# Gathering expert tiles four ahead, and handing them on behind the store

**Profile.** How to read it: one execution, slowest core, us unless ns; L and a number is a source line. 1 busy time by engine, 2 the same in 40 slices (tenths; PEclk the granted TensorE clock), 3 DMA queues, 4 the chain that set the end, 5 groups by cost and what they waited for, 6 DMA issues and landing times.

```text
span 1003.1 us, 18634 instructions
## 1 busy us (share of the span) xinstructions
PE 853.4 (85%) x6641; PEld 784.2 (78%) x6642; DVE 660.3 (66%) x1066; ACT 442.9 (44%) x817; POOL 507.0 (51%) x884
## 2 busy tenths in 40 slices
PE   0558897888989999999999998588889979798985
PEld 0446786778878898888898988588889869787884
DVE  5969897979789999999776561682222425247721
ACT  5776736555555655665334431331111414136411
POOL 1295987899988798989840000032212222223312
PEclk9768999989999999999999999779999989898988
DMA  9300243332423424133111103344111141416211
GB/s 299 95 19 29 78 123 84 95 108 82 116 77 92 100 71 125 56 101 82 46 39 60 40 27 136 136 159 164 40 31 41 39 157 37 154 46 243 73 32 40
DMA packets 41810, 89.53 MB, mean 89 GB/s; under 512 B 6248, under 2 KB 23664, under 8 KB 40416
## 3 DMA queue, kind: packets, MB, share of 16 engines
q1 hardware_dynamic: 37632, 76.04, 24.8%
q0 software_dynamic: 4096, 12.40, 3.8%
HBM read 69.55 MB, written 17.69 MB: 87 GB/s over the span
## 4 chain that ended last, share of the span: by engine, by line
PE 40%; DVE 23%; issue 12%; DMA 11%; ACT 7%; POOL 3%; SPq 1%; DVEq 1%; POOLq 1%; ACTq 0%
DMA g_in<-x_scratch,rows_in 9%; PE mm L1686 7%; PE mm L1690 6%; PE mm L1687 6%; PE yu L1686 3%; PE sc L1743 3%; PE yu L1687 3%; PE yu L1690 2%; POOL out_rows L2133 2%; DVE l_im L1136 2%; DVE l_re L1135 2%; DVE h_sb L1155 2%; PE yu L1784 2%; PE yu L1764 2%; DVE g_o L1538 2%
## 5 line engine op out<-in xcount | busy, mean ns | idle before, releaser
L1686 PE MATMUL mm<-up_hi,x_hi 128*128 128x384 f32 x432 | 158.1, 366 | 28.9 <-DVE h_sb L1155 15.4
L1687 PE MATMUL mm<-up_lo,x_hi 128*128 128x384 f32 x432 | 148.3, 343 | 0.0
L2053 POOL TENSOR_TENSOR c_re<-ring 112x128 f32<-112x128 f32 x165 | 101.0, 612 | 80.6 <-DVE ring L1108 47.2
L2054 POOL TENSOR_TENSOR c_im<-ring 112x128 f32<-112x128 f32 x165 | 119.3, 723 | 0.0
L1686 PEld LDWEIGHTS mm<-up_hi,x_hi 128*128 128x128 f32 x432 | 82.4, 191 | 44.8 <-DVE h_sb L1155 18.5
L1690 PE MATMUL mm<-up_hi,x_lo 128*128 128x384 f32 x432 | 101.6, 344 | 0.0
L1538 DVE TENSOR_SCALAR g_o<-yu,table_gate 128x384 f32 (+1 forms) x30 | 18.5, 617 | 125.9 <-POOLq L2129 84.6
L2133 POOL DMA_INDIRECT out_rows<-g_o,rows_out x30 | 36.8, 1228 | 117.2 <-DVE g_o L1538 110.2
L2057 POOL TENSOR_TENSOR ring<-c_re,c_im 112x64 f32<-112x64 f32 x165 | 95.2, 577 | 0.0
L2056 POOL TENSOR_TENSOR ring<-c_re,c_im 112x64 f32<-112x64 f32 x165 | 84.0, 509 | 12.9
L1686 PE MATMUL yu<-e_hi,gh_hi 128*128 128x384 f32 x240 | 90.4, 377 | 0.0
(11 more groups left out here) (263 smaller groups left out, 2308.8 us busy)
## 6 DMA issues: line engine op xcount, KB each, us to landing
raw<-in_moe_w SPq DMA_DIRECT2D x16, 1536.0 KB, 9.2
a_dn<-in_a_laid SPq DMA_DIRECT2D x18, 384.0 KB, 6.8
an_scratch<-a_dn SPq DMA_DIRECT2D x18, 384.0 KB, 2.3
ring<-an_scratch SPq DMA_DIRECT2D x18, 384.0 KB, 5.6
q_in<-in_q_laid SPq DMA_DIRECT2D x24, 224.0 KB, 3.0
k_in<-in_k_laid SPq DMA_DIRECT2D x24, 224.0 KB, 3.2
v_in<-in_v_laid SPq DMA_DIRECT2D x24, 192.0 KB, 3.3
x_scratch<-x_sb SPq DMA_DIRECT2D x24, 192.0 KB, 2.2
```

What stands on the lines that cost most here:

```text
L1686: nc.tensor.matmul(out, hi[:, x, :], w_hi(x), start=(x == 0), stop=False)
L1687: nc.tensor.matmul(out, hi[:, x, :], w_lo(x), start=False, stop=False)
L2053: nc.gpsimd.tensor_tensor(c_re[:, 0:count, :, :], cur, bc(prev[:, :, 0, :], 2, 2), ALU.mult).then_inc(chain_prod, 1)
L2054: nc.gpsimd.tensor_tensor(c_im[:, 0:count, :, :], cur, bc(prev[:, :, 1, :], 2, 2), ALU.mult).then_inc(chain_prod, 1)
```

**Timings so far.**

| | before |
|---|---|
| median of 3 runs | 1006.08 us (1002.09 to 1007.3) |
| the profiled execution, own time | 1004.85 us |
| its span in the trace | 1003.1 us |
| mean granted TensorE clock | 0.937 of full speed |
| TensorE matmul busy | 853.4 us (85%) |
| VectorE / ScalarE / GpSimd busy | 660.3 / 442.9 / 507.0 us |
| chain that ended last, share of gathers (`g_in<-x_scratch`) | 9% of the span |

**Computes.**

```python
x = attention(q, k, v, a)            # gated linear attention, 3072 tokens x 384
x = max(x @ w1, x @ w2, x @ w3) @ w_out
expert_idx = argmax(normed(x) @ normed(emb).T / tau)      # one of E = 8 experts per token
gate_w = softmax(...)[expert_idx]
out = zeros((3072, 384))
for e in range(E):
    mask = expert_idx == e
    h = maximum(x[mask] @ w1[e], 0.0)                     # w1[e]: 384 x 1024
    out[mask] = gate_w[mask, None] * (h @ w2[e])          # w2[e]: 1024 x 384
```

**Modification.**

`expert_tile(t)` gathers tile t+4 in place of t+3, and `pass_on`, which waits for the landing and raises `g_here`, stands behind the store. Tile 0 goes through the same step. The slot tables grow by two entries, since more tiles are gathered beyond the last one.

```diff
-    SLOTS = N // P + E + 2
+    SLOTS = N // P + E + 4
...
             def expert_tile(t, pair, x):
-                fetch_next(t + 3, 1 - x)
-                pass_on(t + 3, pair + x + 1, 1 - x)
+                fetch_next(t + 4, x)
                 store_tile(t, pair, x)
+                pass_on(t + 4, pair + 2, x)
...
-            total = pool.value_load(tiles_i[0:1, 1, E - 1:E], min_val=E, max_val=SLOTS - 3)
-            store_tile(0, 0, 0)
+            total = pool.value_load(tiles_i[0:1, 1, E - 1:E], min_val=E, max_val=SLOTS - 5)
+            expert_tile(0, 0, 0)
             expert_tile(1, 0, 1)
...
-            held(g_fetched[0], 16 * ((total + 4) // 2))
-            held(g_fetched[1], 16 * ((total + 3) // 2))
+            held(g_fetched[0], 16 * ((total + 5) // 2))
+            held(g_fetched[1], 16 * ((total + 4) // 2))
```

More of the change, by code:

```diff
@@ L997, in expert @@
             def expert(e, split):
-                begin = act.value_load(tiles_i[0:1, 0, ds(e, 1)], min_val=1, max_val=SLOTS - 4)
-                end = act.value_load(tiles_i[0:1, 1, ds(e, 1)], min_val=1, max_val=SLOTS - 3)
+                begin = act.value_load(tiles_i[0:1, 0, ds(e, 1)], min_val=1, max_val=SLOTS - 6)
+                end = act.value_load(tiles_i[0:1, 1, ds(e, 1)], min_val=1, max_val=SLOTS - 5)
                 count = end - begin
@@ L1007, in expert @@
                     with act.If(count % 2 > 0):
-                        last = act.value_load(tiles_i[0:1, 2, ds(e, 1)], min_val=1, max_val=SLOTS - 4)
+                        last = act.value_load(tiles_i[0:1, 2, ds(e, 1)], min_val=1, max_val=SLOTS - 6)
                         single(last)
@@ L1020, in _ @@
             act.wait_ge(tiles_ready, 1)
-            end = act.value_load(tiles_i[0:1, 1, 0:1], min_val=1, max_val=SLOTS - 3)
+            end = act.value_load(tiles_i[0:1, 1, 0:1], min_val=1, max_val=SLOTS - 5)
             single(0, (0, 1), very_first=True)
@@ L1026, in _ @@
             with act.If((end + 1) % 2 > 0):
-                last = act.value_load(tiles_i[0:1, 2, 0:1], min_val=1, max_val=SLOTS - 4)
+                last = act.value_load(tiles_i[0:1, 2, 0:1], min_val=1, max_val=SLOTS - 6)
                 single(last)
@@ L1595, in expert @@
             def expert(e):
-                begin = dve.value_load(tiles_i[0:1, 0, ds(e, 1)], min_val=1, max_val=SLOTS - 4)
-                end = dve.value_load(tiles_i[0:1, 1, ds(e, 1)], min_val=1, max_val=SLOTS - 3)
+                begin = dve.value_load(tiles_i[0:1, 0, ds(e, 1)], min_val=1, max_val=SLOTS - 6)
+                end = dve.value_load(tiles_i[0:1, 1, ds(e, 1)], min_val=1, max_val=SLOTS - 5)
                 split = e + 1 if not isinstance(e, int) else None
@@ L1606, in expert @@
                     with dve.If(count % 2 > 0):
-                        last = dve.value_load(tiles_i[0:1, 2, ds(e, 1)], min_val=1, max_val=SLOTS - 4)
+                        last = dve.value_load(tiles_i[0:1, 2, ds(e, 1)], min_val=1, max_val=SLOTS - 6)
                         single(last)
@@ L1615, in _ @@
                 split_lo(0, n)
-            end = dve.value_load(tiles_i[0:1, 1, 0:1], min_val=1, max_val=SLOTS - 3)
+            end = dve.value_load(tiles_i[0:1, 1, 0:1], min_val=1, max_val=SLOTS - 5)
             single(0, 1, very_first=True)
@@ L1621, in _ @@
             with dve.If((end + 1) % 2 > 0):
-                last = dve.value_load(tiles_i[0:1, 2, 0:1], min_val=1, max_val=SLOTS - 4)
+                last = dve.value_load(tiles_i[0:1, 2, 0:1], min_val=1, max_val=SLOTS - 6)
                 single(last)
@@ L1971, in expert @@
             def expert(e, x_slot):
-                begin = pe.value_load(tiles_i[0:1, 0, ds(e, 1)], min_val=1, max_val=SLOTS - 4)
-                end = pe.value_load(tiles_i[0:1, 1, ds(e, 1)], min_val=1, max_val=SLOTS - 3)
+                begin = pe.value_load(tiles_i[0:1, 0, ds(e, 1)], min_val=1, max_val=SLOTS - 6)
+                end = pe.value_load(tiles_i[0:1, 1, ds(e, 1)], min_val=1, max_val=SLOTS - 5)
                 count = end - begin
@@ L1980, in expert @@
                     with pe.If(count % 2 > 0):
-                        last = pe.value_load(tiles_i[0:1, 2, ds(e, 1)], min_val=1, max_val=SLOTS - 4)
+                        last = pe.value_load(tiles_i[0:1, 2, ds(e, 1)], min_val=1, max_val=SLOTS - 6)
                         single(last, e, False)
@@ L1987, in _ @@
             fetch_x(0, 0, 0)
-            end = pe.value_load(tiles_i[0:1, 1, 0:1], min_val=1, max_val=SLOTS - 3)
+            end = pe.value_load(tiles_i[0:1, 1, 0:1], min_val=1, max_val=SLOTS - 5)
             single(0, 0, True, very_first=True)
@@ L1993, in _ @@
             with pe.If((end + 1) % 2 > 0):
-                last = pe.value_load(tiles_i[0:1, 2, 0:1], min_val=1, max_val=SLOTS - 4)
+                last = pe.value_load(tiles_i[0:1, 2, 0:1], min_val=1, max_val=SLOTS - 6)
                 single(last, 0, False)
```

**Estimate beforehand.** TensorE should set the expert phase's pace but waits for late gathers in GpSimd's fixed order. 1006 less 36 (waits), 3 (last scaling) and 5 (clock) gives 962 us, range 953 to 974.

**Outcome.** The edit saved 5.5% of the run time.

| | before | after |
|---|---|---|
| median | 1006.05 us (4 runs) | 950.75 us (4 runs, 948.1 to 952.29) |
| ratio | | 0.9454, 95% interval 0.942 to 0.9488 |
| span in the trace | 1003.1 us | 950.6 us |
| mean granted clock | 0.937 | 0.948 |
| TensorE matmul busy | 853.4 us | 841.3 us |

The kernel is 55 us faster. The forecast was 962 us, with 953 to 974 as the range: the direction was right, the gain too small by 11 us.

The account below looks back on a forecast made before the run.

Parts of the forecast that it names:

- Waits: Expert phase: TensorE loses 39.3 us in 14 waits for late second inputs; 36 us of that counted as removed.
- the last output: End of the expert phase: the last scaling loses a gather's landing too, 3 us, an estimate.
- Clock: TensorE in the expert phase: fewer gaps should keep the granted clock high, for another 5 us (estimate).
- The way to the other side: Expert phase: denser stream granted clock 0.80, not about 0.94, adding 48 us, ending about 1010; slower given 0.02.
- Distance and order: GpSimd, expert phase: gathers one step earlier, landing no longer before permission and store; together they remove 36 us of waits.

**Why the prediction had the direction right and the gain too small.**

**The main cause: TensorE no longer waits for gathered inputs, and this pays twice.** In the expert phase, from the first scaled output to the last, the time fell from 319.4 to 264.7 us. 38.8 of these 54.7 us are idle time of TensorE that is gone. The other 15.9 us are the same matmuls, some 1773, done faster, in 260.6 instead of 276.5 us, because the granted clock rose from 0.94 to 1.00.

**Waits: right.** The forecast took 36 of 39.3 us of waits for the copied input as removed, and 3 us more from the last output. Measured: no such wait is left, and the idle time fell by 38.8 us. The near agreement with 39 us is in part luck. All 39.3 us of waits went, but the last scaling had come only some 1 us behind TensorE's last matmul and now comes 0.2 us behind it, so it brought under 1 us and not 3. TensorE's other idle time, VectorE's splits of weights above all, grew by about 1 us, to 4.1 us.

**Clock: the term that was mis-sized, 5 us forecast and 15.9 us measured.** This is the step that failed. The forecast had read a clock of 0.86 in a stretch where TensorE waited 7 of 25 us, and expected only a little of the loss back. That loss could have been read from the profile before: with a clock of 0.94 over 276 us of matmuls, about 16 us are lost against 1.00 (estimate: 0.06 of 276 us). That all of it hung on the waits had to be tested. With twelve waits (44.3 us) put back into the changed kernel by a VectorE sum ahead of the copies, TensorE's busy time rose by 23.4 us and the kernel took 1018.9 us instead of 950.75. When five of those twelve gaps were filled with useless matmuls the kernel took 1012.4 us. In the profiled runs the phase was 8.2 us shorter for more work, and 8.0 of these lay in the five pairs. Behind one wait of 3.5 us the granted clock was 0.50, the level of 1.2 GHz, for 4 us of full work; behind three of the twelve it stayed at 1.00, so the loss is a sum over many waits and not a fixed price of each. The Trainium skill states the rule (TensorE: Matmul & The Clock Gate, "What's actually happening"): "the default state is throttled, and activity releases the throttle." By that rule the trace agrees: 0.50 behind that wait, and 1.00 over the stretch with the gaps filled.

**The way to the other side did not come.** The forecast's strongest rival was that a denser stream would be granted less clock, say 0.80. It was granted 1.00 through the whole phase, with TensorE busy 260.6 of 264.7 us.

**Distance and order: the forecast didn't part them, and both are needed.** With the gather four tiles ahead but its landing still awaited in front of the store, the kernel took 967.5 us (ratio 0.9648, against 0.9454 for the whole change). So the distance alone brings 36.7 us (1004.1 us before on the same chip), about two thirds. Over ten tiles, nearly all of expert 0, it brings all: 87.2 us against 87.5 us with the whole change. Moving the landing behind the store brings the rest, 17 us by the medians and 19 us by the ratios. It does so at the later and shorter experts, where that kernel took 14.6 us longer than the whole change. There a gather beside a weight load took 6.4 us from its issue to the next step of GpSimd, so the circle of gather, landing, permission, scaling and store took 10.1 us for that tile where it takes 7.3 us undisturbed, and VectorE's copy of the next inputs stood behind it. TensorE waited 13.4 us for such copies.

**The rest.** 54.7 us were gained in the phase, and it began 2.1 us later than in the profiled run before, which makes 52.5 us of span; the medians differ by 55.3 us. Of the 2.1 us, 0.7 stood already at the first gather; where the others come from was not traced.

**What to carry to other kernels.**

Price the waits of TensorE in a stretch with the clock that goes with them: take the mean granted clock of the stretch and count the shortfall from 1.00 on the busy time as part of the prize, here 15.9 us on top of 38.8. The estimate also holds with the waits put back (0.08 of 284 us is 22.7 us, measured 23.4). Don't price it per us of waiting: with the distance alone, 13.4 us of waits in pieces of up to 3.1 us came with a clock of 0.99, and the matmuls of the later experts took only 1.8 us more. When one engine issues loads, waits for their landing and stores results in a fixed order, move the wait for the landing behind everything that doesn't need it, and give the load enough distance that this can be done without a deadlock. A circle that fits into the period when memory is quiet (two of 7.3 us in 17.5 us) need not fit beside large loads (10.1 us).

**What the runs showed of the hardware that was not expected.**

- Standing still cost more than its own length: 44.3 us of waits, in twelve pieces of up to 4.2 us, made the same matmuls 23.4 us slower. Useless matmuls in five of the gaps brought 6.5 us by the medians and 8.2 us in the profiled phase.
- Waits of the same length had different costs behind them: of two waits of 3.50 us one was followed by 4 us at a clock of 0.50, the other by 4 us at 1.00. A wait of 2.03 us was followed by a window with 0.62.
- 18 more matmuls in each copy of a loop body brought three waits of TensorE of 4.9 to 6.3 us at entries to later experts, together with 11 packets of instruction traffic in 100 us where there had been 3. With the same matmuls in one loop alone there were none of those waits. That code loading is the cause was not tested by itself.
